# Attention and mixture kernel: low parts of the summed down weights on GpSimd in eight expert steps, and another order of transfers at the change of batch

### Which function is being tuned?

```python
# _moe_ref: x is the attention output, (1536, 512)
h = x @ w_in
g = h * (1.0 / (1.0 + np.exp(-h)))
x = g @ w_out

# _moe2_ref
logits = x @ w_gate
P = np.exp(logits - logits.max())
for _ in range(8):
    P /= P.sum(1, keepdims=True) + 1e-09
    P /= P.sum(0, keepdims=True) + 1e-09
    P *= N / E
out = np.zeros((N, D), dtype=np.float32)
for e in range(E):
    h = np.maximum(x @ w1[e], 0.0)
    out += P[:, e:e + 1] * (h @ w2[e])
```

### Which lines change?

VectorE no longer makes the low parts of the summed down weights; GpSimd makes them, each directly behind the sums of the same pair. In step 11, the last of the first batch, ScalarE casts the sums of pair 1 ahead of the splitting of the second batch's tokens. On the SyncE queue the three kept up-weight loads of step 12 are issued farther apart (behind the stored sums of pairs 1, 2 and 3), the first share is loaded in step 7 instead of at the end of step 11, and in steps 12 to 19 the fourth up-weight load of a step is issued behind two loads of down weights.

```diff
--- before.py
+++ after.py
@@ -500,7 +500,8 @@
                             sp.wait_ge(up_ready, len(PIECES) * FAST_QUAD)
                             sp.wait_ge(down_ready, FT * FAST)
                             sp.wait_ge(down_summed, 4 * PAIRS_KEPT)
-                            sp.wait_ge(dsum_ready, PAIRS_KEPT)
+                            if m == 2:
+                                sp.wait_ge(dsum_ready, PAIRS_KEPT)
                         else:
                             sp.wait_ge(group_done, 2 * (m - 2))
                         for n in range(2):
@@ -544,14 +545,13 @@
                     if s > 0:
                         next_up(quad + 5)
                     if s == FAST - 1:
+                        save_sums(s, 1)
                         load_fast_up(FAST_QUAD)
-                        save_sums(s, 1)
                         next_down(tile + 6)
-                        load_fast_up(FAST_QUAD + 1)
                         next_down(tile + 7)
-                        load_fast_up(FAST_QUAD + 2)
                         save_pair(s, 2)
                         save_sums(s, 2)
+                        load_fast_up(FAST_QUAD + 1)
                     else:
                         for j in range(3):
                             if s + 1 in turns:
@@ -571,8 +571,10 @@
                     if s == GATE + 2:
                         sp.wait_ge(mix_copied, 1)
                         sp.dma_start(mix_kept[:], mix_rows()).then_inc(mix_saved, 16)
+                    if s == GATE + 3:
+                        load_share(0)
                     if s == FAST - 1:
-                        load_share(0)
+                        load_fast_up(FAST_QUAD + 2)
                         for m in range(3):
                             load_fast_w(m)
                     if blk == NBLK - 1:
@@ -583,10 +585,12 @@
                 for s in range(FAST, STEPS):
                     e, quad = s - FAST, s * FP
                     load_share(e + 1)
-                    for i in range(FP):
+                    for i in range(FP - 1):
                         load_fast_up(quad + UP_BUFS + i)
                     for k in range(7):
                         load_fast_w(7 * e + 3 + k)
+                        if k == 1:
+                            load_fast_up(quad + UP_BUFS + FP - 1)
                 for t in range(QB // 2, QB):
                     sp.wait_ge(rows_ready[0], t - QB // 2 + 1)
                     sp.dma_start(out[(QB + t) * P:(QB + t + 1) * P, :], rows_out[:, t, :]).then_inc(stored, 16)
@@ -737,17 +741,25 @@
                     if quad > FP and quad % FP == 1 and blocks[quad // FP - 1][1] < HALVES:
                         pool.wait_ge(hid_ready, 4 * (quad - 1))
                     sum_up(quad)
+                def low_sums(s, p):
+                    pool.wait_ge(dsum_h_ready, FT // 2 * (s - GATE) + p + 1)
+                    nc.gpsimd.tensor_tensor(dsum_l, dsum[:], dsum_h.bitcast(F32), ALU.subtract).then_inc(dsum_ready, 1)
+
                 for s in range(GATE, FAST):
                     quad = s * FP
                     sum_down(s, 0)
+                    low_sums(s, 0)
                     sum_down(s, 1)
+                    low_sums(s, 1)
                     if s < FAST - 1:
                         sum_up(quad + 5)
                     sum_down(s, 2)
+                    low_sums(s, 2)
                     if s < FAST - 1:
                         sum_up(quad + 6)
                         sum_up(quad + 7)
                     sum_down(s, 3)
+                    low_sums(s, 3)
                     if s < FAST - 2:
                         sum_up(quad + 8)
                 for n in range(QUADS - FAST_QUAD):
@@ -1439,13 +1451,15 @@
                     if blocks[s][1] < HALVES:
                         split_up((s + 1) * FP, 0)
                     turn = turns.index(s + 1) if s + 1 in turns else None
+                    if s == FAST - 1:
+                        high_sums(s, 1)
                     if turn is not None:
                         split_x(turn, 0)
                     split_up((s + 1) * FP, 1)
                     if turn is not None:
                         split_x(turn, 1)
                     split_up((s + 1) * FP, 2)
-                    if s >= GATE:
+                    if GATE <= s < FAST - 1:
                         high_sums(s, 1)
                     if s == GATE:
                         gate_down_work(s)
@@ -1717,11 +1731,6 @@
                     dve.wait_ge(xc_h_ready, SLOTS * n + slot + 1)
                     nc.vector.tensor_tensor(xc_l[slot][:], x_slot(c, slot), xc_h[slot][:].bitcast(F32),
                                             ALU.subtract).then_inc(xc_ready, 1)
-
-                def low_sums(s, p):
-                    pair = FT // 2 * (s - GATE) + p
-                    dve.wait_ge(dsum_h_ready, pair + 1)
-                    nc.vector.tensor_tensor(dsum_l, dsum[:], dsum_h.bitcast(F32), ALU.subtract).then_inc(dsum_ready, 1)
 
                 def add12(s, i):
                     quad = s * FP + i
@@ -1845,8 +1854,6 @@
                         split_up(quad + 1, 2)
                     elif s == 0 and i == 1:
                         split_down(1)
-                    elif s >= GATE and i == 1:
-                        low_sums(s, 0)
 
                 def gate_down_work(s):
                     tile, quad = s * FT + DOWN_BUFS, (s + 1) * FP + 1
@@ -1859,14 +1866,12 @@
                     split_down(tile + 1)
                     round_on(5)
                     split_down(tile + 2)
-                    low_sums(s, 2)
                     split_up(quad + 1, 0)
                     round_on(6)
                     split_up(quad + 1, 1)
                     split_up(quad + 1, 2)
                     split_down(tile + 3)
                     round_on(7)
-                    low_sums(s, 3)
 
                 def down_work(s):
                     gate = s == GATE
@@ -1884,8 +1889,6 @@
                         split_up((s + 1) * FP, piece)
                     if turn is not None:
                         split_x(turn, 1)
-                    if s >= GATE:
-                        low_sums(s, 1)
                     if gate:
                         gate_down_work(s)
                         return
@@ -1902,13 +1905,9 @@
                             split_down(s * FT + j + 1)
                         elif turn is None or j == FT - 1:
                             split_down(s * FT + j)
-                        if s >= GATE and j == DOWN_BUFS + 1:
-                            low_sums(s, 2)
                         if j < DOWN_BUFS + 2:
                             for piece in range(len(PIECES)):
                                 split_up((s + 1) * FP + 1 + j - DOWN_BUFS, piece)
-                    if s >= GATE:
-                        low_sums(s, 3)
 
                 def take(s):
                     c, blk = blocks[s]
```

### What does the profiler show before the change?

One profiled execution on the slowest core, in us unless ns is written; L12 is line 12 of the kernel. 1 busy time (PEld: TensorE's weight loads), 2 busy tenths in 40 slices (PEclk: granted clock), 3 DMA queues, 4 the chain that ended last, 5 costly groups with the idle time before them and its releaser, 6 DMA issues.

```text
span 1360.6 us, 22616 instructions
## 1 busy us (share of the span) xinstructions
PE 1313.6 (97%) x8119; PEld 1243.4 (91%) x8119; DVE 875.1 (64%) x1510; ACT 580.6 (43%) x1155; POOL 495.4 (36%) x498
## 2 busy tenths in 40 slices
PE   8999999999999999999999999779999999999998
PEld 7899999999879898988989897679999999999998
DVE  8876687577786675656666574544645647464656
ACT  7874445263526263545445352232322424232232
POOL 6554030414253635444544523222241504233150
PEclk9999999999999999999999999889999999999999
DMA  9723121216486969687786966677878778777825
GB/s 331 236 85 109 38 79 56 78 47 240 178 328 229 379 226 358 254 315 298 290 331 252 356 247 263 231 268 229 278 223 284 244 237 282 224 268 231 275 105 171
DMA packets 138896, 311.31 MB, mean 229 GB/s; under 512 B 8000, under 2 KB 88224, under 8 KB 130592
## 3 DMA queue, kind: packets, MB, share of 16 engines
q1 hardware_dynamic: 138784, 309.82, 64.5%
HBM read 189.16 MB, written 120.64 MB: 228 GB/s over the span
## 4 chain that ended last, share of the span: by engine, by line
PE 78%; DMA 13%; DVE 6%; ACT 2%; POOL 1%; issue 1%; SPq 0%; ACTq 0%; DVEq 0%; POOLq 0%
PE bank L889 42%; PE bank L998 16%; PE bank L955 10%; DMA down_kept<-dsum_hl 8%; PE bank L958 5%; DMA fast_w<-down_kept 2%; PE bank L805 2%; DVE dsum_hl L1724 2%; PE bank L788 2%; DVE up_hl L1695 1%; PE bank L772 1%; DMA up_hl<-up_kept 1%; ACT dsum_hl L1323 1%; DMA even_share<-mix_kept 1%; POOL dsum L715 0%
## 5 line engine op out<-in xcount | busy, mean ns | idle before, releaser
L889 PE MATMUL bank<-xc_h,up_hl 128*128 128x384 f32 x2240 | 589.0, 337 | 29.8 <-DVE x_sb L1930 12.1
L889 PEld LDWEIGHTS bank<-xc_h,up_hl 128*128 128x128 f32 x2240 | 407.8, 188 | 39.5 <-DVE x_sb L1930 15.0
L889 PE MATMUL bank<-xc_l,up_hl 128*128 128x384 f32 x1120 | 375.8, 336 | 0.0
L958 PE MATMUL bank<-down_hl,hid_h 128*128 128x512 f32 x768 | 238.4, 392 | 2.8 <-DVE down_hl L1700 2.8
L998 PE MATMUL bank<-fast_h,fast_w 128*128 128x384 f32 x896 | 234.5, 337 | 1.7 <-DMA fast_w<-down_kept 1.6
L889 PEld LDWEIGHTS bank<-xc_l,up_hl 128*128 128x128 f32 x1120 | 211.3, 189 | 1.1
L958 PEld LDWEIGHTS bank<-down_hl,hid_h 128*128 128x128 f32 x768 | 143.3, 188 | 31.9 <-DVE down_hl L1700 4.5
L998 PEld LDWEIGHTS bank<-fast_h,fast_w 128*128 128x128 f32 x896 | 162.9, 187 | 3.2 <-DMA fast_w<-down_kept 3.2
L653 POOL TENSOR_TENSOR up_raw<-up_raw 128x256 f32<-128x256 f32 x48 | 48.5, 1011 | 297.6 <-DMA up_raw<-w_up 162.8
L998 PE MATMUL bank<-fast_l,fast_w 128*128 128x384 f32 x448 | 150.8, 337 | 0.0
L958 PE MATMUL bank<-down_hl,hid_l 128*128 128x512 f32 x384 | 149.9, 390 | 0.0
(11 more groups left out here) (159 smaller groups left out, 1814.6 us busy)
## 6 DMA issues: line engine op xcount, KB each, us to landing
up_kept<-up_hl SPq DMA_DIRECT2D x32, 1792.0 KB, 9.9
up_hl<-up_kept SPq DMA_DIRECT2D x32, 1792.0 KB, 7.6
fast_w<-down_kept SPq DMA_DIRECT2D x56, 1024.0 KB, 5.8
down_kept<-dsum_hl SPq DMA_DIRECT2D x32, 1024.0 KB, 8.8
up_raw<-w_up SPq DMA_DIRECT2D x48, 512.0 KB, 5.3
down_raw<-w_down SPq DMA_DIRECT2D x96, 256.0 KB, 3.2
down_kept<-down_hl SPq DMA_DIRECT2D x32, 512.0 KB, 6.0
v_sb<-vw SPq DMA_DIRECT2D x44, 256.0 KB, 4.4
```

The source lines that it names most:

```text
L889: mm = nc.tensor.matmul(ps[:, 0:HALF], a[quad % UP_BUFS][:, w, k, :], b[x][:, k, :], start=(n == 0 and not add), stop=(n == 5), skip_group ...
L958: mm = nc.tensor.matmul(ps[:], x[a][:, t // 3, t % 3 * P:t % 3 * P + P], w[b], start=start, stop=stop)
```

### How fast was the old version?

| | |
|---|---|
| median of 3 runs | 1364.25 us (1363.93 to 1364.4) |
| profiled execution: time | 1362.35 us |
| profiled execution: span | 1360.6 us |
| TensorE busy | 1313.6 us, 97% |
| VectorE busy | 875.1 us, 64% |
| ScalarE busy | 580.6 us, 43% |
| GpSimd busy | 495.4 us, 36% |
| mean granted TensorE clock | 0.993 of full speed |

### What was predicted before the run?

The prediction took TensorE to bound the kernel where the change acts, with no slack at down tile 6. It summed 1364 + 21 (six steps) - 1 (change of batch) = 1384 us, range 1363 to 1397.

### Did it help?

The edit cost 2.0% of the run time.

The changed kernel takes 1391.14 us (median of 4 runs, 1388.44 to 1396.55) against 1364.33 us (median of 4 runs of the kernel before): ratio 1.0197, 95% interval 1.017 to 1.0225. It is 27 us slower. The profiled execution took 1388.44 us with a span of 1386.7 us, 26.1 us more than before.

What follows compares the result with a forecast made beforehand.

Steps and rivals of the forecast that it cites:

- That the six middle steps pay, the first and the last expert step not: First batch's eight expert steps: a stall in each of six; the first and last are ordered otherwise.
- 3 to 4 us of stall per step: Six expert steps: up sums of quad 6 behind pair 2's low part and a later store stall TensorE 3 to 4 us.
- 21 us for the six steps: Six expert steps of the first batch: their stalls together add about 21 us.
- A low part of 2.5 us on GpSimd: Subtraction of low sums, 1024 columns: about 2.5 us on GpSimd against 1.23 on VectorE.
- -1 us at the change of batch: Change of batch: the 9.1 us wait behind VectorE goes, the 10 us wait grows nearly as much; net about -1 us.
- The other side, 1345 us: Six steps lose nothing, 19.1 us of waits at the change of batch go: about 1345 us; chance of faster 0.12.

### Why was the prediction right, and where its sizes were off?

**The main cause.** The kernel became 27 us slower (1391.14 against 1364.33 us) because GpSimd runs in order. With the low part of pair 2 placed ahead of the up sums of quad 6, those sums wait for a chain of store, cast and subtraction; ScalarE casts their result ahead of down tile 6; and TensorE, which had no slack at that tile, stood idle in each of six steps, 20.8 us in all, and ran at the lower clock behind five of these waits, so that its work in these steps took some 10 us longer. With only the two groups of operations swapped, so that the up sums came first and GpSimd still did all the work, the waits for tile 6 fell to 4.1 us and the kernel took 1372.36 us, 7 us more than the kernel before beside it (1365.04 us). With VectorE doing the work and GpSimd merely waiting at the same place, the waits stayed at 15.4 us and the kernel took 1375.62 us, 10.3 us more than without that wait. So the order by itself costs 10 us, and the work on GpSimd in the better order 7 us. The other 10 of the 27 us appear only where both come together: the longer operation, 2.40 us instead of 1.23, stands in the same chain. How much of these is its length and how much the hold-ups of VectorE was not measured.

**Slower, with the time in the range.** The forecast was 1384 us (1363 to 1397); the time was 1391 us.

**That the six middle steps pay, the first and the last expert step not.** Right. The trace has exactly six waits for tile 6, 3.0 to 4.1 us, at 466, 535, 602, 672, 739 and 807 us, and none in the first and last step.

**3 to 4 us of stall per step.** Right in size, 3.5 us on average. The way to it was partly wrong, as the step that ends at 672 us shows. I had the store of pair 1 begin 1 to 2 us later. It began 4.0 us after its cast instead of 3.5, and landed sooner, so that the cast of pair 2 came 13.2 us after that of pair 1 (13.8 before). From the cast of pair 2 to the end of GpSimd's up sums I had reckoned at least 7.1 us, and it was 7.3 (660.17 to 667.44). What I had too short was the rest, from there to TensorE's start: 2.5 us in the sum, 4.2 us in the trace (667.44 to 671.69), since beside GpSimd VectorE took 2.30 us for the two late up subtractions and some 1.2 instead of 0.7 us for the tile. The two errors cancelled, which was luck.

**21 us for the six steps.** Mis-sized: 28.3 us. The sum counted only the new stalls, and these came to 20.8 us. It had no term for the clock: five of the six waits were followed by a stretch at half clock, and TensorE's work in the six steps took 10.5 us longer. The other, small waits in these steps fell from 5.3 to 2.0 us.

**A low part of 2.5 us on GpSimd.** Right: 2.40 us at the median, up to 2.86 us beside VectorE. The Trainium skill, page "GPSIMD Engine Reference", section "3.1 Elementwise — side-by-side cycle accounting", has a two-input fp32 operation 1.96 times as long on GpSimd as on VectorE; the trace agrees, 2.40 to 1.22 us.

**-1 us at the change of batch.** Nearly right: -2.9 us from step 11 to the end in the profiled runs, and with that half of the change alone the kernel took 1365.37 against 1365.04 us, no difference. The reason was wrong in its sizes: the wait behind VectorE (9.1 us) went as I said, but the wait for the fourth kept up weights grew from 10.0 to 13.7 us only, not by nearly 9. The rest went to waits that I had not named: those for the stored down weights in the last eight steps rose from 1.6 to 7.4 us.

**The other side, 1345 us.** Did not come. GpSimd had idle time enough (40% busy even after the change), but not at the place where the order put it.

### What carries over to other kernels?

Moving an operation to an idle engine moves its waits too: ask what stands behind it in that engine's order, who needs that, and how much slack the last of the chain has. A busy share of 36% tells nothing of this; a row in which the critical engine resumes 0.05 us after its input is ready does. If the operation must move, put what others need soon ahead of it, but look at what that delays in turn: one swap gained 19 us, a second like it lost 11 of them again. And count a wait of some microseconds on TensorE as more than itself, since the clock may fall behind it.

### What did the runs show of the hardware?

VectorE's subtractions and GpSimd's sums and subtractions held each other up for nearly whole instructions. In the changed kernel, timeline from 648 to 652 us:

```profile
648.10 2.86 POOL L746 TENSOR_TENSOR dsum_hl<-dsum,dsum_hl 128x1024 fp32r<-128x1024 f32 x1 [11.78 <-ACT dsum_hl L1335]
648.62 2.89 DVE L1714 TENSOR_TENSOR down_hl<-down_raw,down_hl 128x512 fp32r<-128x512 f32 x1
```

A subtraction of 0.68 us took 2.89 us and ended at 651.51, 0.55 us after GpSimd's ended at 650.96. In the kernel before, a sum of 0.75 us on GpSimd took 5.99 us, to 831.32, while VectorE's additions and subtractions ran without a pause until 830.71:

```profile
825.33 5.99 POOL L715 TENSOR_TENSOR dsum<-down_raw 128x256 f32<-128x256 f32 x1 [17.90 <-DVE dsum_hl L1724]
```

By the Trainium skill, page "SBUF — State Buffer", section "SBUF: two separate sides", the shared port pair is "an exclusive lock, not a bandwidth split"; both rows agree.

The length of a wait did not decide whether TensorE's clock fell behind it. In the kernel in which GpSimd only waited, a 3.61 us wait that ended at 529.23 us left the clock at full speed, and a 2.14 us wait that ended at 660.48 us did not:

```profile
524.00:533.00 9.00, 5.39 (x25) 4.12 (x24) 4.58 (x4) 2.56 (x5) 8.19 (x10) 1.00 1.03 365
655.00:666.00 11.00, 8.86 (x32) 6.89 (x31) 5.69 (x5) 3.33 (x5) 8.40 (x10) 0.84 1.01 411
```

So the price of such a wait differs from step to step. It may differ from run to run as well: the five runs of this kernel took 1375.0 to 1380.22 us, the two above 1379 us at a mean granted clock of 0.986 and 0.987, the three below 1376 us at 0.990 and 0.991.
